# The second group's x loaded from GpSimd's queue at the program's beginning

### What is the reference?

```python
w = np.exp(w - np.max(w, axis=-1, keepdims=True))     # weight_gen: 4 x 4096 x 8 x 7
w = w / (np.sum(w, axis=-1, keepdims=True) + 1e-09)
x_unf = x_pad[:, idx, :].reshape(B, S, K, H, group)   # x: 4 x 4096 x 192, K = 7, H = 8
y = np.einsum('bshk,bskhg->bshg', w, x_unf).reshape(B * S, D)
h = y @ w_in                                          # 192 x 2048
g = np.where(h >= 1, h, np.where(h <= -1, 0.0, (h + 1) ** 2 / 4))
out = g @ w_out                                       # 2048 x 192
```

### Which lines change?

The second group's x is loaded by four DMAs from GpSimd's queue, behind its three setup instructions and ahead of `late_taps`, instead of by four DMAs from ScalarE's queue behind the loads of the second group's gens. They count on a semaphore of their own, so the counts that later groups wait for on `x_loaded[1]` fall by four loads.

```diff
+        second_x_loaded = sem("second_x_loaded")
...
-        def load_x(eng, pair, b, q):
+        def load_x(eng, pair, b, q, loaded=None):
...
-                          ).then_inc(x_loaded[b], 16)
+                          ).then_inc(x_loaded[b] if loaded is None else loaded, 16)
...
-            edge_loads = EDGE_X if b == 0 else QUADS
+            edge_loads = EDGE_X if b == 0 else 0
...
-            pool.wait_ge(x_loaded[1], 16 * QUADS)
+            pool.wait_ge(second_x_loaded, 16 * QUADS)
...
             nc.gpsimd.memset(gen_exp[:, :, K:K + 1], EPS).then_inc(eps_set, 1)
+            for q in range(QUADS):
+                load_x(pool, 0, 1, q, second_x_loaded)
...
             for q in range(QUADS):
                 load_gen(act, 0, 1, q)
-            for q in range(QUADS):
-                load_x(act, 0, 1, q)
```

### What did one profiled run look like?

The page is one execution under the profiler, slowest core; times in us unless marked ns, Lnnn a source line. Parts: engine busy times, 40 slices in busy tenths (PEclk is TensorE's granted clock), DMA queues, the critical chain, the costliest instruction groups (busy, mean ns, idle before and its releaser), DMA issues.

```text
span 1128.8 us, 28108 instructions
## 1 busy us (share of the span) xinstructions
PE 1119.4 (99%) x9738; PEld 1102.9 (98%) x9738; DVE 791.3 (70%) x1280; ACT 876.0 (78%) x1652; POOL 811.1 (72%) x577
## 2 busy tenths in 40 slices
PE   8999999999999999999999999999999999999998
PEld 7789999999999999999999999999999999999997
DVE  7877667777667776677776677766777766777665
ACT  5988777777778777777877787777778778777775
POOL 6798787676886767877678876778767688676600
PEclk9999999999999999999999999999999999999999
DMA  9523334322334323344223343233442233432111
GB/s 199 103 57 64 54 66 79 79 56 41 65 74 79 70 51 51 65 79 79 57 43 63 74 79 70 53 49 65 79 79 58 45 60 74 79 76 50 25 44 33
DMA packets 289753, 75.26 MB, mean 67 GB/s; under 512 B 266368, under 2 KB 271104, under 8 KB 289728
## 3 DMA queue, kind: packets, MB, share of 16 engines
q1 hardware_dynamic: 280656, 73.76, 33.5%
q10 hardware_dynamic: 9072, 1.18, 0.9%
HBM read 24.69 MB, written 12.58 MB: 33 GB/s over the span
## 4 chain that ended last, share of the span: by engine, by line
PE 93%; POOL 3%; issue 1%; DMA 1%; ACTq 1%; ACT 0%; DVE 0%; POOLq 0%; DVEq 0%
PE slot L1122 44%; PE acc_main L1150 29%; PE acc_rest L1161 19%; POOL taps_all L508 1%; DMA x_in<-in_x 1%; POOL conv L536 1%; POOL out_w_main L662 0%; ACTq L318 0%; DMA gen_in<-in_weight_gen 0%; POOL main_low L655 0%; ACTq L311 0%; POOL conv L537 0%; POOL taps_all L536 0%; POOL out_w_side L662 0%; PE acc_rest L1171 0%
## 5 line engine op out<-in xcount | busy, mean ns | idle before, releaser
L1122 PE MATMUL slot<-xt,main_high 64*128 64x512 f32 x2008 | 695.5, 386 | 0.4 <-DVE gate_low L883 0.3
L1150 PE MATMUL acc_main<-gate_high,out_w_main 64*128 64x512 f32 x2024 | 620.8, 386 | 1.5 <-DVE gate_low L883 1.4
L883 DVE TENSOR_TENSOR gate_low<-slot,gate_high 128x512 fp32r<-128x512 f32 x506 | 349.7, 691 | 313.9 <-ACT gate_high L757 308.8
L746 ACT ACTIVATE squares<-slot 128x512 f32<-128x512 f32 x506 | 301.7, 596 | 199.0 <-PE slot L1122 198.3
L1150 PE MATMUL acc_main<-gate_low,out_w_main 64*128 64x512 f32 x1012 | 390.8, 386 | 0.0
L1161 PE MATMUL acc_rest<-gate_high,out_w_side 64*128 64x512 f32 x1012 | 390.7, 386 | 0.0
L1161 PE MATMUL acc_rest<-gate_low,out_w_side 64*128 64x512 f32 x1012 | 390.7, 386 | 0.0
L1122 PE MATMUL slot<-xt,main_low 64*128 64x512 f32 x1004 | 388.0, 386 | 0.0
L1122 PE MATMUL slot<-xt,side_high 64*128 64x512 f32 x1004 | 387.6, 386 | 0.0
L1150 PEld LDWEIGHTS acc_main<-gate_high,out_w_main 64*128 64x128 f32 x2024 | 372.0, 184 | 4.7 <-DVE gate_low L883 3.2
L1122 PEld LDWEIGHTS slot<-xt,main_high 64*128 64x128 f32 x2008 | 369.5, 184 | 3.1 <-DVE gate_low L883 1.2
(11 more groups left out here) (136 smaller groups left out, 708.3 us busy)
## 6 DMA issues: line engine op xcount, KB each, us to landing
xt<-xt SPq DMA_DIRECT2D x128, 128.0 KB, 2.8
xt<-rest_turn SPq DMA_DIRECT2D x128, 128.0 KB, 3.0
x_in<-in_x SPq DMA_DIRECT2D x118, 132.0 KB, 3.0
out<-taps_all SPq DMA_DIRECT2D x189, 64.0 KB, 1.8
taps_all<-taps_all SPq DMA_DIRECT2D x31, 128.0 KB, 2.2
gen_in<-in_weight_gen SPq DMA_DIRECT2D x122, 28.0 KB, 2.0
out_raw<-in_moe_w_out SPq DMA_DIRECT2D x4, 384.0 KB, 6.0
x_in<-in_x ACTq DMA_DIRECT2D x6, 132.0 KB, 8.7
```

Of the source, the lines that this page charges most:

```text
L746: nc.scalar.activation(half_relu[n % 2], tile_slot(pair, b, n)[:], ACT.Relu, scale=0.5, bias=0.5).then_inc(relu_done, 1)
L883: nc.vector.tensor_tensor(gate_low[n % GATES][:], tile_slot(pair, b, n)[:], gate_high[n % GATES][:].bitcast(F32), ALU.subtract).then_inc(g ...
L1122: ins = nc.tensor.matmul(tile_slot(pair, b, n)[:], weights(part, kind, n, rows), xt_part[b][rows, :], start=(j == 0), stop=(j == UNITS - 1))
L1150: ins = nc.tensor.matmul(acc_main[b][:], out_w_main[rows, n, 1 if j == 1 else 0, :], gate[rows, :], start=(turn == 0 and i == 0), stop=(tu ...
```

### What were the times without the change?

| what | value |
|---|---|
| time, median of 3 runs | 1130.37 us (1130.01 to 1130.68) |
| the profiled execution: its time, its span | 1130.56 us, 1128.8 us |
| TensorE matmul busy | 1119.4 us, 99% of the span |
| ScalarE, GpSimd, VectorE busy | 876.0, 811.1, 791.3 us |
| x loads by ScalarE's queue (6) | 132.0 KB each, median 8.7 us from issue to landing |
| x loads of the first group, issues begin | 1.71 us (SyncE), 1.78 us (ScalarE) |
| GpSimd's last setup instruction ends (memset L679) | 1.58 us |
| first half-sum of the late taps ends, VectorE takes it | about 11.35 us, 12.26 us |
| DMA engines busy, about 2.5 to 28 us | 0.8 of the time or more |

### What was predicted before the run?

The prediction took TensorE to bound the kernel. It summed +1.5 us for the late start and about -0.3 us for waits removed to +1.2 us, giving 1131.6 us, range 1129.4 to 1136.5 us.

### Did it help?

| | before | after |
|---|---|---|
| time, median of 6 runs each | 1130.61 us (1130.01 to 1130.87) | 1136.34 us (1135.14 to 1136.98) |
| the profiled execution: time, span | 1130.56 us, 1128.8 us | 1136.34 us, 1134.5 us |
| VectorE's first tap of the first group starts | 7.15 us | 11.10 us |
| TensorE's first hidden product starts | 16.13 us | 21.18 us |
| waits for `gate_low` behind that (matmuls) | 1.4 + 0.3 us | 2.2 + 0.4 us |

A forecast was written before the change was run, and what follows sets the result against it.

The forecast's parts named there:

- the case held likeliest, within 0.2%: Whole kernel: the time stays within 0.2% of the kernel before; chance 0.56, against 0.06 for faster and 0.38 for slower.
- its slow side: GpSimd may make descriptors more slowly than ScalarE's queue issues them; slower by over 0.2% had chance 0.38, range up to 1136.5 us.
- 1: TensorE, busy 99% of the span: only moving its first hidden product, at 16.13 us, or removing later waits moves the end.
- 2: ScalarE's queue is freed of 5.65 us of issues, but the first product waits for xt, not for ScalarE's first weight split.
- 3: First group's x landing: a third queue taking up to a third of the engines delays it 0 to 2.7 us; 1.5 taken.
- 4: GpSimd's start: four issues at ScalarE's price end at 7.2 us, 0.5 us late, within 0.9 us of slack before VectorE's use.
- The slow case of about 1135 us: GpSimd's issues at twice ScalarE's price: the late taps start 6 us late and the end moves to about 1135 us.
- 5: TensorE's later waits: GpSimd's 3.3 us wait for the second x ends none of them; about 0.3 us of waits removed.

### Why was the prediction right about the sign and wrong about the size?

The forecast was 1131.6 us, slower by about 1.2 us, within 1129.4 to 1136.5 us. Measured were 1136.34 us, slower by 5.7 us. The direction was right, and so was the main mechanism, a late landing of the first group's x; its size was not. The measured time lies at the upper end of the range, and the case held likeliest, within 0.2%, did not come. That the range held it is in part luck: its slow side was drawn for slow issues on GpSimd, which did not come.

**The main cause is the late landing of the first group's x.** It came late because GpSimd's queue moved the second group's x beside it. VectorE started on it at 11.10 us instead of 7.15 us, 3.95 us of the 5.7 us. With none, one, two and four of the second group's loads issued from GpSimd's queue at the beginning, that start was at 7.15, 8.53, 9.35 and 11.10 us in the profiled executions, and the median times were 1130.6, 1132.3, 1133.9 and 1136.3 us. With the four loads from SyncE's queue, nearly as early but behind the first x, it was at 6.96 us (1132.2 us in all), and with the four on GpSimd's queue behind its late taps at 6.95 us (1132.0 us).

The steps, as the prediction put them:

1. *TensorE bounds the kernel, so only a later first product or its later waits count.* Right. The first product moved by 5.05 us and the later waits of the matmuls for `gate_low` by 0.9 us; the sum, 5.95 us, is near the 5.7 us of the spans.
2. *ScalarE's freed queue brings nothing.* Right for the start: in the kernel after, ScalarE was free for its first weight split early, but the weights landed only at 11.97 us, and the first product waited for `xt` as before.
3. *A third queue takes up to a third of the DMA engines, so the first x is late by 0 to 2.7 us; 1.5 us was taken.* This term was mis-sized. It measured 3.95 us in the profiled execution, and 1.8 us in a profiled execution of the changed kernel with only more warming products. An equal share of the engines for each queue could give 2.7 us at most. GpSimd's queue moved the x in packets of 4,224 bytes and ScalarE's in packets of 192 bytes; from 7 to 9 us the last 33 packets of ScalarE's queue crept along beside 85 packets of GpSimd's queue and 103 of SyncE's, which held 0.43 MB. The landing is that of the slowest of all its packets, so a stragglers' tail counts in full: read one by one, 98% of the 1,408 x packets of ScalarE's queue had started by 5.87 us before and 7.05 us after, 1.2 us later, and the last one started at 6.12 us before and 9.31 us after, 3.2 us later. That packets take turns is the rule of the Trainium skill ("DMA: Bandwidth & Descriptors", section "Queues, rings and completion order"); the trace agrees with it, but no run here changed the packets' size alone, so that part of the explanation is argued and not shown. Nor can it be the whole of the delay: with one load early, GpSimd's last large packet ended at 5.55 us, and from 5.6 to 6.1 us the other two queues still got only 517 small packets through, where they had got 686 through in half a microsecond before; why stays open. Shown is that the time grows with the amount in that queue, and that the delay of the first x is gone when the same loads stand behind it.
4. *GpSimd's four issues last 5.65 us and end 0.5 us too late, or at twice the price 6 us too late.* They took 2.94 us and ended at 4.75 us, 2.25 us ahead of need. ScalarE's issue price was no measure for them. The slow case of about 1135 us came with nearly its time, but by another way.
5. *About 0.3 us of TensorE's waits go, since GpSimd's wait for the second x ends none of TensorE's.* Wrong in sign: 0.9 us came. GpSimd's taps of the second group, freed of the wait for their x, now start 2.43 us after the first product (23.61 - 21.18) instead of 4.64 us (20.77 - 16.13), right behind the tap weights. Some of VectorE's splits with both inputs in SBUF then meet them. In the kernel after, VectorE's timeline has

```profile
23.97 1.77 DVE L993 TENSOR_TENSOR out_w_side<-out_raw,out_w_side 128x256 fp32r<-128x256 f32 x1
...
26.26 1.43 DVE L656 TENSOR_TENSOR main_low<-main_raw,main_high 128x512 fp32r<-128x512 f32 x1
...
28.81 0.57 DVE L656 TENSOR_TENSOR side_low<-side_raw,side_high 128x256 fp32r<-128x256 f32 x1
...
30.77 1.94 DVE L656 TENSOR_TENSOR side_low<-side_raw,side_high 128x384 fp32r<-128x384 f32 x1
```

   where the kernel before has

```profile
18.95 0.42 DVE L992 TENSOR_TENSOR out_w_side<-out_raw,out_w_side 128x256 fp32r<-128x256 f32 x1
20.39 0.68 DVE L655 TENSOR_TENSOR main_low<-main_raw,main_high 128x512 fp32r<-128x512 f32 x1
22.48 1.79 DVE L655 TENSOR_TENSOR side_low<-side_raw,side_high 128x256 fp32r<-128x256 f32 x1
25.39 0.70 DVE L655 TENSOR_TENSOR side_low<-side_raw,side_high 128x384 fp32r<-128x384 f32 x1
```

   Three long ones against one. The gates behind them come late, and TensorE's timeline after gets a wait of 0.54 us and one of 0.50 us near the start:

```profile
30.31 0.50 PE L1151 MATMUL acc_main<-gate_high,out_w_main 64*128 64x512 f32 x1 [0.54 <-DVE gate_low L884]
35.43 0.49 PE L1151 MATMUL acc_main<-gate_high,out_w_main 64*128 64x512 f32 x1 [0.50 <-DVE gate_low L884]
```

   The same three long splits and the same 2.2 us of waits stand in the trace of the kernel before with fewer warming products, where the second x happened to land at 19.14 instead of 20.77 us, with all loads in their old places. With one early load, with two, and with four and more warming products the taps started 2.4 to 2.6 us behind the product too, and the waits were 2.2 us again. So this goes with the taps' start against the product, not with the queue; that the splits are long because of the taps is read from their overlap, and no run took the taps away. The Trainium skill ("SBUF — State Buffer", section "Who interferes with whom") states that VectorE and GpSimd contend for a shared pair of ports where VectorE reads two SBUF inputs and GpSimd's instruction reads SBUF, and that the lock is an exclusive one; the long splits agree with it.

6. *What no term covered: TensorE's clock.* Left idle for 4.29 us, it ran the sums of the first group at a granted clock of 0.50, and the gap from VectorE's first tap to the product grew from 8.98 to 10.08 us, 1.1 us. The gap stayed at 8.99 us in the two traces with a late x and a full clock (one load early; more warming products). It was 9.40 us with two loads early, where the clock fell after 2.21 us without work, though it had not fallen after 2.68 us with one. The kernel before, with 2 warming products instead of 16 and the x in time, showed a gap of 9.66 us, so 0.7 us of it is measured alone.

Sum after the fact: 3.95 (landing) + 1.1 (clock) + 0.9 (waits for `gate_low`) = 5.95 us, against 5.7 us of span.

Left open is what makes the landing vary between executions of the same loads: with all four early it was 3.95 us late in one and 1.8 us in another, less than the 2.2 us with two.

### What carries over to other kernels?

A load that isn't urgent should stand behind the urgent one in a queue that the urgent one uses, not in another queue at the same time: behind it in SyncE's queue the 528 KB cost the first x nothing, beside it in GpSimd's they cost 3.95 us. But it then stands ahead of what comes next: the weights landed later, and at 1132.2 us that kernel too was slower than the one before (1130.5 us), as was every other placement that was run. When the first input of a chain becomes late, look at what the bound engine does meanwhile, since its idle time here cost 1.1 us more through the clock. And an engine that gets its input earlier may only meet another one sooner: the 3.3 us that GpSimd had waited for its x were no loss. With the x there, its taps started 2.2 us earlier against the first product, and 0.9 us of waits came with it.

### What did the runs show of the hardware?

- GpSimd's queue moved the second x in packets of 4,224 bytes, ScalarE's in packets of 192 bytes; four issues took 2.94 us on GpSimd, with 0.70 us as their median, and 5.65 us on ScalarE in the kernel before, from 6.94 us on.
- Four loads of 132 KB beside the first x delayed it by 3.95 us in one profiled execution and by 1.8 us in another.
- After 2.68 us without work TensorE's granted clock was still 1.00 in one trace, and after 2.21 us it fell to 0.50 in another.
- After 5.19 us without work TensorE's four sums took 2.07 instead of 1.13 us although the clock column showed 1.00; durations of equal matmuls are the better witness there.
- VectorE's `side_low` over 128x384 took 0.70 us in one trace and 1.94 us in another, with GpSimd's tap products beside it in the slow case.
